# Gate logits as token tiles of 16 columns beside the layer's sums, and three expert units ahead of the gated output

## The edit

The gate's logits are made in another form and at another place, and the first expert's order, buffers and weight preparation follow.

- `gate_tile(tt)` makes the logits of one tile of 128 tokens: x (`XTh`, `XTl`) is the weight operand and `wgs`, now only 16 columns wide, moves: 8 matmuls of 128x16. They go to columns 384 to 479 of banks 4 and 5, beside the layer's running sums. Tiles 0 to 8 are issued one after each `mlp_out(3, f)`, f = 3 to 11; tiles 9 to 11, which need the last chunk, after the second quarter of unit 1. `gate_rows`, `gate_fold`, `lrows`, `fold` and its small DMA are gone.
- DVE fills `wgs` after the first chunk of the layer, without the memset, and reads the logits with two reductions that add high and low part.
- A round has six DVE instructions and not eight: the two additions of 1e-9 are replaced by a ninth row and a thirteenth column of `gate` that hold it.
- The plan of expert 0 is H1, H2, H3, Y0, Y1, H4, Y2, Y3, H5, Y4, H6, Y5, H7, Y6, Y7 (H0 inside the layer's last chunk as before). One round stands behind each `hidden_lo` from unit 1's third quarter to unit 3's second.
- ACT and DVE do unit 0's `hidden_hi` and `hidden_lo` ahead of the last `x2_hi_part` and `x2_lo_part`.
- Fourth hidden buffers `hh3`, `hl3`, and a place of its own (`w1h_e`, `w1l_e`) for w1 slice 1, so that POOL can prepare it once the last hidden tile is done (f = 11 of the last chunk). w2 slice 1 is prepared before the all-reduces, right after the layer's end.

```diff
-        (lrows, wgs), o5 = pack(o_free, ("lrows", [P, NCH, HS], F32), ("wgs", [P, DT, P], F32R))
+        (w1h_e, _, w1l_e), _ = pack(
+            o_win + 19456, ("w1h_e", [P, 4, 2, P], F32R), ("w1_gap", [P, 5120 // 4], F32), ("w1l_e", [P, 4, 2, P], F32R))
+        (hh3, hl3), _ = pack(o_free, ("hh3", [P, 2, 2, HS], F32R), ("hl3", [P, 2, 2, HS], F32R))
...
+        FIRST_PLAN = (("H", 1), ("H", 2), ("H", 3), ("Y", 0), ("Y", 1), ("H", 4), ("Y", 2), ("Y", 3), ("H", 5),
+                      ("Y", 4), ("H", 6), ("Y", 5), ("H", 7), ("Y", 6), ("Y", 7))
...
-                plan = [("H", 0), ("H", 1), ("H", 2), ("Y", 0), ("Y", 1)]
-                for s in range(3, NU):
-                    plan += [("H", s), ("Y", s - 1)]
-                return plan + [("Y", NU - 1)]
+                return FIRST_PLAN
...
+        def gate_logit(tt):
+
+            return ps[:, 4 + tt // QT, HS + (tt % QT) * 2 * E:HS + (tt % QT + 1) * 2 * E]
...
+            def gate_tile(tt):
+
+                b, ts = tt // QT, slice((tt % QT) * P, (tt % QT + 1) * P)
+                if tt == 0:
+                    pe.wait_ge(wg_ready, 2)
+                pe.wait_ge(x2_lo, (tt // CT + 1) * DT)
+
+                for k in range(DT):
+                    for m, xt_ in enumerate((XTh, XTl)):
+                        last = pe.matmul(gate_logit(tt), xt_[:, b, k, ts], wgs[:, k, :], start=False,
+                                         stop=(k == DT - 1 and m == 1), skip_group_check=True)
+                last.then_inc(gate_logits, 1)
...
                     mlp_out(c, f)
+                    if not more and 3 <= f < 3 + NT - CT:
+                        gate_tile(f - 3)
...
-                        if s == 1 and q == 2:
-                            for gc in range(NCH):
-                                gate_rows(gc)
-                        if s == 2 and q == 0:
-                            gate_fold()
-                        if s > 0:
-                            plain_quarter(s, q)
+                        plain_quarter(s, q)
+                        if s == 1 and q == 1:
+                            for tt in range(NT - CT, NT):
+                                gate_tile(tt)
...
             def sinkhorn_round(r):
-                chain(dve.tensor_reduce(rsum, gate[:].rearrange("p e t -> p t e"), AX.X, ALU.add))
-                chain(dve.tensor_scalar(rsum, rsum, 1e-9, None, ALU.add))
+
+                chain(dve.tensor_reduce(rsum, gate[:, :, 0:NT].rearrange("p e t -> p t e"), AX.X, ALU.add))
                 chain(dve.reciprocal(rsum, rsum))
...
             def first_expert():
+                for q in range(4):
+                    hidden_lo(0, 0, q)
+                x2_lo_part(NCH - 1)
+                gate_pads()
+                r = 0
                 for kind, s in expert_plan(0):
                     if kind == "H":
-                        if s == 2:
-                            gate_start()
                         for q in range(4):
-                            if s == 2:
-                                sinkhorn_round(q)
+                            if s == 1 and q == 2:
+                                gate_start()
                             hidden_lo(0, s, q)
-                        if s == 2:
-                            for r in range(4, SINK):
+                            if (s, q) >= (1, 2) and r < SINK:
                                 sinkhorn_round(r)
+                                r += 1
...
             w1_part(0, 0)
             w2_part(0, 0)
+            w1_part(0, 1)
             pool.wait_ge(mlp_done, NCH * FT)
-            w1_part(0, 1)
+            w2_part(0, 1)
 
             pool.wait_ge(sk_max, 1)
             pool.partition_all_reduce(sk[:, 193:194], sk[:, 192:193], P, RMAX).then_inc(sk_gmax, 1)
             for r in range(SINK):
                 pool.wait_ge(sk_col, r + 1)
                 pool.partition_all_reduce(sk[:, 232:232 + E], sk[:, 220:220 + E], P, RADD).then_inc(sk_colsum, 1)
-            w2_part(0, 1)
```

More of the change, by code:

```diff
@@ L635, in _ @@
             mlp_chunk(NCH - 1, False)
-            def gate_rows(c):
-                pe.wait_ge(x2_lo, NCH * DT)
-                pe.wait_ge(wg_ready, 3)
-                for k in range(DT):
-                    for m, xt_ in enumerate((XTh, XTl)):
-                        last = pe.matmul(ps[:, 4 + c, 0:HS], wgs[:, k, :], x_chunk(xt_, c, k),
-                                         start=(k == 0 and m == 0), stop=(k == DT - 1 and m == 1))
-                last.then_inc(logit_rows, 1)
-            def gate_fold():
-                for c in range(NCH):
-                    pe.wait_ge(rows_read, c + 1)
-                    for i in range(CT):
-                        last = pe.matmul(ps[:, 4 + c, i * E:(i + 1) * E], lrows[0:2 * E, c, i * P:(i + 1) * P],
-                                         fold[0:2 * E, :], start=True, stop=True)
-                last.then_inc(gate_logits, 1)
             def expert_out(e, s):
@@ L866, in _ @@
             mlp_step(NCH, 1, reads=False)
[L867 removed]
             def gate_exp():
[L870 to L872 removed]
                 act.wait_ge(sk_nmax, 1)
[L874 removed]
+                act.wait_ge(gate_ready, 2)
+                act.activation(gate[:, 0:E, 0:NT], sk[:, 0:E * NT].rearrange("p (e t) -> p e t", e=E), ACT.Exp,
                                bias=sk[:, 200:201]).then_inc(sk_exp, 1)
@@ L888, in plain_hidden @@
                     hidden_hi(0, s, q, q)
+                    if s == 1 and q == 1:
+                        gate_exp()
             def split_sums(c):
@@ L901, in first_expert @@
             def first_expert():
-                for s in range(NU):
-                    if s == 2:
-                        gate_exp()
+                plain_hidden(0)
+                x2_hi_part(NCH - 1)
+                for s in range(1, NU):
                     plain_hidden(s)
```

77 lines of the change are left out of this document (37 added, 40 removed).

## The program it belongs to

```python
# 1: clustered attention, x = attn(q, k, v)                 x: [1536 tokens, 512]
# 2: rational layer
h = x @ w_in; g = P(h) / (Q(h) + 1e-6); x = g @ w_out       # w_in [512, 2048], w_out [2048, 512]
# 3: eight experts under a doubly normalised gate
logits = x @ w_gate                                          # [1536, 8]
P = np.exp(logits - logits.max())
for _ in range(8):
    P /= P.sum(1, keepdims=True) + 1e-09
    P /= P.sum(0, keepdims=True) + 1e-09
    P *= N / E
for e in range(8):
    h = np.maximum(x @ w1[e], 0.0)                           # w1[e] [512, 1024]
    out += P[:, e:e + 1] * (h @ w2[e])                       # w2[e] [1024, 512]
```

## Baseline

| | before |
|---|---|
| median of 3 runs | 1656.54 us (1649.92 to 1658.1) |
| the profiled execution: time, span | 1654.81 us, 1653.0 us |
| PE busy | 1568.1 us, 95% of the span, 8265 matmuls |
| DVE, ACT, POOL busy | 67%, 38%, 39% |
| mean granted TensorE clock | 0.984 of full speed |
| last matmul of the rational layer starts | 617.52 us |
| expert 0's first Y part, first and second tile group | 654.32 us, 669.95 us |
| first matmul of expert 1 | 780.05 us |

### Its profile

The page is one execution under the profiler, slowest core; times in us unless marked ns, Lnnn a source line. Parts: engine busy times, 40 slices in busy tenths (PEclk is TensorE's granted clock), DMA queues, the critical chain, the costliest instruction groups (busy, mean ns, idle before and its releaser), DMA issues.

```text
span 1653.0 us, 25634 instructions
## 1 busy us (share of the span) xinstructions
PE 1568.1 (95%) x8265; PEld 1433.3 (87%) x8265; DVE 1111.0 (67%) x2086; ACT 626.5 (38%) x1300; POOL 637.7 (39%) x484
## 2 busy tenths in 40 slices
PE   5888888899999998699999999999999999999998
PEld 5777777789999998598998998998998998988987
DVE  5989898889888874444655655655655655655655
ACT  5888888888777741011211211211211211211211
POOL 4777776600000111289335235235235235235230
PEclk9999999999999998899999999999999999999999
DMA  4322332120000000010111011011011011011002
GB/s 112 90 80 81 87 89 79 36 89 1 1 1 0 26 26 13 26 39 13 52 39 39 27 39 38 25 38 38 25 38 38 25 38 38 25 38 38 25 13 76
DMA packets 76227, 67.91 MB, mean 41 GB/s; under 512 B 17168, under 2 KB 58256, under 8 KB 76176
## 3 DMA queue, kind: packets, MB, share of 16 engines
q1 hardware_dynamic: 76176, 67.25, 13.6%
HBM read 64.09 MB, written 3.15 MB: 41 GB/s over the span
## 4 chain that ended last, share of the span: by engine, by line
PE 80%; DVE 9%; issue 5%; ACT 4%; POOL 0%; DVEq 0%; ACTq 0%; DMA 0%; POOLq 0%
PE ps L672 11%; PE ps L673 11%; PE ps L674 11%; PE ps L561 8%; PE ps L560 8%; PE ps L562 8%; PE ps L597 3%; PE ps L598 3%; PE ps L599 3%; PE ps L516 2%; PE ps L518 2%; PE ps L517 2%; DVE OH L979 2%; ACT Pb L764 1%; DVE PTl L1021 1%
## 5 line engine op out<-in xcount | busy, mean ns | idle before, releaser
L1201 DVE SCALAR_TENSOR_TENSOR acc<-ps,gate,acc 128x512 f32<-128x512 f32 x372 | 278.8, 750 | 191.7 <-PE ps L674 191.7
L672 PE MATMUL ps<-w2h,hh 128*128 128x512 f32 x768 | 300.8, 392 | 13.7 <-DVE acc L1198 10.0
L673 PE MATMUL ps<-w2l,hh 128*128 128x512 f32 x768 | 300.5, 391 | 0.0
L674 PE MATMUL ps<-w2h,hl 128*128 128x512 f32 x768 | 300.3, 391 | 0.0
L881 ACT ACTIVATE hh<-ps 128x384 fp32r<-128x384 f32 x256 | 119.3, 491 | 401.0 <-PE ps L562 210.8
L1164 DVE SCALAR_TENSOR_TENSOR hl<-ps,hh 128x384 fp32r<-128x384 f32 x256 | 141.2, 553 | 112.8 <-ACT hh L881 107.0
L917 ACT ACTIVATE p1s<-ps 128x384 f32<-128x384 f32 x56 | 27.5, 491 | 453.8 <-PE ps L562 453.8
L672 PEld LDWEIGHTS ps<-w2h,hh 128*128 128x128 f32 x768 | 145.1, 189 | 43.0 <-DVE acc L1198 10.4
L674 PEld LDWEIGHTS ps<-w2h,hl 128*128 128x128 f32 x768 | 145.0, 189 | 30.5
L673 PEld LDWEIGHTS ps<-w2l,hh 128*128 128x128 f32 x768 | 145.2, 189 | 28.3
L1344 POOL TENSOR_SCALAR w1h<-raw 128x1792 fp32r<-128x1792 f32 x28 | 47.8, 1708 | 291.3 <-PE ps L562 291.0
(11 more groups left out here) (150 smaller groups left out, 3653.1 us busy)
## 6 DMA issues: line engine op xcount, KB each, us to landing
raw<-in_w SPq DMA_DIRECT2D x64, 256.0 KB, 3.1
raw<-in_w SPq DMA_DIRECT2D x32, 512.0 KB, 3.3
qd<-in_qT SPq DMA_DIRECT2D x32, 192.0 KB, 3.2
kd<-in_kT SPq DMA_DIRECT2D x32, 192.0 KB, 3.1
wst_in<-in_w_in SPq DMA_DIRECT2D x16, 256.0 KB, 2.6
qk<-in_qT SPq DMA_DIRECT2D x16, 192.0 KB, 3.1
qk<-in_kT SPq DMA_DIRECT2D x16, 192.0 KB, 3.3
vraw<-in_v SPq DMA_DIRECT2D x16, 192.0 KB, 2.5
```

What stands on the lines that cost most here:

```text
L672: pe.matmul(o, lh, w2h[b][:, fh, :], start=(fh == 0), stop=False)
L673: pe.matmul(o, lh, w2l[b][:, fh, :], start=False, stop=False)
L674: last = pe.matmul(o, ll, w2h[b][:, fh, :], start=False, stop=(fh == 1))
L1201: dve.scalar_tensor_tensor(out=acc[:, tt, :], in0=y, scalar=g, in1=acc[:, tt, :], op0=ALU.mult, op1=ALU.add).then_inc(y_added, 1)
```

## On the chip

Run time went down by 1.4%.

The changed kernel took 1632.46 us (median of 4 runs, 1627.52 to 1635.8), beside 1656.53 us (4 runs, 1649.92 to 1658.1) for the kernel before on the same chip: a ratio of 0.986, with a 95% interval of 0.9823 to 0.9897. The prediction was 1629.5 us, with a range of 1624 to 1637. The profiled execution took 1633.07 us, of which the span is 1631.3 us.

A forecast was written before the change was run, and what follows sets the result against it. PE, busy 95% of the span, bounds the kernel; gains lie in its idle holes and half clock behind them. 27.6 + 0.9 - 2.6 = 25.9 us off 1654.8 gives 1628.9, stated as 1629.5 us, range 1624 to 1637.

The forecast's parts named there:

- The layout on PE: From the layer's last matmul on, PE's new order without waits starts expert 1 at 752.42, not 780.05: 27.6 us earlier.
- The gate matmul's price: Each of the 96 gate-tile matmuls of 128x16 takes 0.105 us, 10.1 in all: 7.6 in the layer, 2.5 in unit 1.
- The rival of 0.184: Gate-tile matmuls pay their weight load in full, 0.184 us each, 5.7 us dearer in the layer; kernel 1635; chance 0.12.
- The lower bound of 0.092: Least price of a gate-tile matmul: the fold's pitch halved for full clock, making 8.8 us for all 96.
- The 0.9 us in the layer: PE's one wait in the layer, for DVE's gl in the last chunk, was counted as gained: 0.9 us.
- Unit 1's start: Behind the layer's last matmul PE does not wait, as unit 0's low part and w1 slice 1 come in time.
- The switch of POOL: POOL's change to the all-reduces after w2 slice 1 costs 7.09 us, so the first all-reduce runs 3.4 us late.
- The rival that it is cheap: POOL's change to the all-reduces takes under 3.7 us and is covered, rounds just in time; kernel 1626.3; chance 0.18.
- The fifth Y tile: In the first Y part PE waits 2.6 us for the first gated addition, delayed by POOL's late all-reduce.
- The second Y part, w1 slice 2 and expert 1: PE waits for POOL at none of these; w1 slice 2 has 2.3 us to spare, expert 1's second unit 4.3.
- The clock in the layer: Granted clock stays at 1.00 through the layer's last chunk although gate tiles stand between full matmuls.
- The slower rival: Small matmuls bring the clock to 1.2 GHz in nine layer steps, 3.9 us each, 35 in all; kernel 1664; chance 0.04.

The follow-up runs named there:

- experiment 3: Changed kernel with w2 slice 1 in buffers of its own, made by POOL before the layer's end together with w1 slice 1; 1626.71 us, ratio to before 0.9837.
- experiment 9: Kernel before with an unused 224-byte tile behind fold, moving later tensors to their addresses in the changed kernel; 1649.06 us in one execution.
- experiment 5: Changed kernel with all twelve gate tiles (96 small matmuls) together inside unit 1 and none in the layer; 1635.66 us, ratio to before 0.9886.
- experiment 1: Changed kernel with ACT and DVE making x's last high and low parts ahead of unit 0's again; 1628.96 us, ratio to before 0.9849.
- experiment 7: Changed kernel with the two additions of 1e-9 back in each round, so eight DVE instructions; 1633.18 us, ratio to before 0.9855.
- experiment 6: Changed kernel with each gate tile's eight matmuls made twice into the same columns, doubling the logits; 1640.94 us in one execution.
- experiment 4: Changed kernel with two H parts, not three, ahead of the first Y part; 1636.94 us, ratio to before 0.9893.
- experiment 8: Changed kernel with both the two additions of 1e-9 back in each round and w2 slice 1 made in the layer; 1635.61 us in one execution.
- experiments 2: Changed kernel with w2 slice 1 behind the all-reduces on POOL again; 1636.07 us, ratio to before 0.9892.
- 3 again: Repetition of the changed kernel with w2 slice 1 made in the layer, on one chip with the changed kernel's repetition; 1628.11 us, ratio to before 0.9834.

## Looking back

### Why the prediction was right

The time, 1632.5, is 3.0 us above the number and inside the range. The steps, in the prediction's order:

- **The layout on PE (27.6 us).** It held. Measured from the layer's last matmul, expert 1 was to start 752.42 - 625.08 = 127.3 us later without waits; experiment 3 shows 126.9. In part this is luck: 1.1 us of expert 0 is addresses (experiment 9), and without them it would be 128.0. The layer was to be 6.7 us longer and was 7.9. A step with a gate tile is 5.09 us (572.06 to 577.15 in the trace after) and one without 4.18 us, so a tile costs 0.91 us and not 0.84: 0.111 for each of its matmuls, and the rest at the change of kinds. Nine of these are 0.6 us more than forecast. The other steps rose from 4.165 to 4.18 us, 0.8 us in all, and experiment 9 has the same 0.8 in the kernel before with the tensors moved.
- **The gate matmul's price (0.105).** Line 431's pitch was the right row, 6% low. The rival of 0.184 fell at full clock, and at half clock the price is 0.213. The lower bound of 0.092, the fold's pitch halved, was no bound: a part of the fold had run at full clock, and in experiment 9 all of it did, at 0.115 a matmul. The figure that the prediction set aside (the Trainium skill, "TensorE: Matmul & The Clock Gate", section "Back-to-back issue gap", about 60 cycles for few columns) is that of an isolated matmul, and the section itself says that it counts too little at small widths because it leaves out the weight load; these runs agree, with 0.111 us. The same page's section "LDWEIGHTS (loading the stationary operand)" prices a load by its columns alone, which makes an estimated 107 ns for 128. At full clock the runs are near that, with 0.105 us for 32 moving columns and 0.111 for 16; the 0.213 at half clock is twice that estimate.
- **The 0.9 us in the layer.** It went, and experiment 5 brings it back by taking the tiles out.
- **Unit 1's start.** No wait, as forecast. But the value of that hole was less than its 4.66 us: experiment 1 puts 3.12 back (3.3 from start to start) and loses 1.1. Of the difference, 0.7 us is the wait at the fifth Y tile and 1.6 the half clock in unit 1, neither of which comes behind the hole. Holes in a row are not worth their sum when a later step waits for another engine. The prediction did subtract a stall of 2.6 for this, so its sum was right where a list of holes would not have been.
- **The switch of POOL.** Taken as 7.09, measured 6.64, and 6.51 in experiment 7. The first all-reduce was to run 3.4 us after DVE's request and ran 3.0 us after it. The rival that it is cheap fell. Experiment 3, which covers it, moved the first all-reduce from 10.7 to 7.9 us behind the layer's end and the first `acc` by 2.3 (the forecast said 2.8). The Trainium skill's rule ("GPSIMD Engine Reference", section "Instruction dispatch", about 6 us) agrees in kind; the trace shows 0.7 us more than the 5.95 measured there, and 6.7 to 7.3 us on the way back.
- **The fifth Y tile (2.6 us).** This is the term that was mis-sized: 0.86, for a reason that the prediction named but left out of the sum. The clock fell in unit 1. PE reached the fifth Y tile 35.0 us behind the layer's end (666.13 - 0.86 - 630.27), and 33.4 us behind it where the clock held (experiment 3; forecast 33.6), so it was 1.6 us later, and that was "mostly eaten by the stall": 0.86 + 1.6 is 2.4 to 2.5. The rest is the first addition, which was 0.4 us earlier than forecast (PE went on 35.9 us behind the layer's end, and was to do so after 36.2). Where both the switch is covered and the clock holds, in experiment 3 and its repetition, PE stands for 0.14 and 0.17 us. "Just in time" was right to some tenths of a us.
- **The second Y part, w1 slice 2 and expert 1.** No wait, as forecast. w1 slice 2 was ready at 674.4, near 677 when PE needed it. In expert 1 POOL ended w1 slice 1 at 763.5, and the second unit starts at 759.43 + 7.31 = 766.74: 3.2 us to spare, forecast 4.3.
- **The clock in the layer.** It stayed at 1.00, and in experiment 6 with twice the small matmuls as well. The slower rival fell. It is the order that matters: experiment 5 shows that the same 96 matmuls stand at half clock for most of their time when they stand together.
- **The attention.** Counted at nothing, and rightly, but not flat. The trace's record of the clock has stretches at half clock in it, and the time goes with their number: 4 in experiment 9 and 331.3 us, 5 in experiment 3 and 332.9, 6 in four kernels and 333.8 to 334.0, 7 in experiment 4 and 334.6, 8 in three kernels and 336.3 to 336.4, 10 in the changed kernel and in experiment 8 with 338.9 and 338.8. One does not fit (9 in experiment 5, 334.8). Since the same kernel had 10 and then 8, and experiment 3 had 5 and then 8, this is the scatter of single executions, and the +4.9 us is no effect of the change. What sets the number in one execution stays open.

In sum, the -26.6 us outside the attention hold -1.4 us of addresses (0.8 more in the layer, 1.1 less in expert 0 and 1.1 less behind it), for which the prediction has no term. Without them it is -25.2 beside the forecast's -25.9.

Not settled: why the clock falls in unit 1. It fell there, about 8 us behind the layer's end, in the changed kernel, its repetition and experiments 4 and 7. It did not in experiments 2, 3, 3 again and 8, which have the same 24 small matmuls and differ in that POOL isn't making w2 slice 1 at the beginning of unit 1. That separates these eight traces, but no run shows a way from one to the other. In experiment 1 POOL does make w2 slice 1 behind the layer and the clock holds, but there PE stood still for 3.12 us first and the gate tiles came 3.4 us later. In experiments 5 and 6 POOL makes it too, and the clock fell at 7.9 and 7.5 us, as with 24 small matmuls.

No version was shown to be faster than the changed kernel. Experiment 3 has the shorter stretch by 2.2 us, twice, with its medians at 1626.71 and 1628.11 us. On one chip it is 1628.11 beside 1629.38, with ranges that overlap almost wholly, so the runs can't tell them apart.

### What to carry to other kernels

Lay the bottleneck engine's new order out in time, and then compute for each wait when the other engine's chain would be done; do not add up the holes. Of two holes in front of one late chain, closing the first widens the second: here 3.1 us closed were worth 1.1.

A switch of POOL between element-wise work and its library calls cost 6.5 to 7.3 us each way here and starts with the configuration instruction: issue it where POOL would wait anyway.

Small matmuls that each load 128 columns of weights cost 0.105 to 0.111 us each here, whether 32 or 16 columns moved, and left the clock alone when they stood by eights or sixteens between full ones. In a row of 96, most of them ran at half clock.

### What was not expected of the hardware

- **Addresses change the pitch of matmuls.** Moving operands by 224 bytes took 128x384 matmuls of expert 0 from 0.1767 to 0.1733 us, while a layer's step of 24 went from 4.165 to 4.18 us. Over this kernel it is 2.2 us less in the experts and 0.8 us more in the layer. Which bit of the address matters was not tried.
- **The switch has a way back.** From the last all-reduce to POOL's next work it took 7.09 us before, 6.79 after, 7.01 and 7.26 in experiments 2 and 3.
- **DVE slows while POOL works element by element.** In the kernel before, DVE's line 1076 (`gl` from TC and `gh`, both in SBUF) takes 0.55 us in most steps of the layer. On DVE's timeline of the last chunk stands:

```profile
573.32 1.01 DVE L1076 SCALAR_TENSOR_TENSOR gl<-TC,gh 128x384 fp32r<-128x384 f32 x1
...
574.92 2.20 DVE L1052 SCALAR_TENSOR_TENSOR TB<-TA,babs,TB 128x384 f32<-128x384 f32 x1
...
579.38 0.60 DVE L1070 SCALAR_TENSOR_TENSOR TC<-TC,ab,ps 128x384 f32<-128x384 f32 x1
579.90 2.21 DVE L1076 SCALAR_TENSOR_TENSOR gl<-TC,gh 128x384 fp32r<-128x384 f32 x1
```

POOL was then making w1 and w2 slice 0, and worked on two inputs from 574.68 to 577.72 and from 579.13 to 581.69 us. In these stretches two of DVE's operations on two SBUF inputs took 2.2 us, where they take 0.61 (line 1052) and 0.55 us (line 1076) otherwise. Line 1070, with an input in PSUM, kept its 0.60. While POOL worked on one input (573.09 to 574.60), line 1076 took 1.01 us. The operation at 579.90 ends where PE's 0.9 us wait for `gl` ends, at 582.17. The Trainium skill ("GPSIMD Engine Reference", section "Specifications") names contention of the two engines for two SBUF inputs, without its size.
